# Transform stage of a DFT and two mixture-of-experts layers: ScalarE copies the mirrored record, stores read from a ring of five quarter buffers, routing reordered, loops written out

**Profile.** One profiled execution on the slowest core, in us unless ns is written; L12 is line 12 of the kernel. 1 busy time (PEld: TensorE's weight loads), 2 busy tenths in 40 slices (PEclk: granted clock), 3 DMA queues, 4 the chain that ended last, 5 costly groups with the idle time before them and its releaser, 6 DMA issues. The chain is left out here.

```text
span 2900.7 us, 64470 instructions
## 1 busy us (share of the span) xinstructions
PE 2682.5 (92%) x22938; PEld 2432.5 (84%) x22938; DVE 1317.6 (45%) x3980; ACT 1168.6 (40%) x2543; POOL 628.6 (22%) x639
## 2 busy tenths in 40 slices
PE   6777776499999999999999979999999999999998
PEld 5676675499899999999999968999999999999997
DVE  8888876144444444444444433333232323333332
ACT  3554455144443444444444423333343333333332
POOL 2445554211111111111111111111111111111111
PEclk9887897799999999999999989999999999999999
DMA  9567773426454536363545232254241523254220
GB/s 287 161 166 202 203 208 123 138 88 212 128 188 159 179 114 224 100 202 90 201 137 188 70 123 70 67 199 137 94 174 43 202 66 116 67 199 155 81 97 28
DMA packets 250174, 412.26 MB, mean 142 GB/s; under 512 B 41354, under 2 KB 192671, under 8 KB 236704
## 3 DMA queue, kind: packets, MB, share of 16 engines
q1 hardware_dynamic: 221568, 332.60, 36.8%
q0 software_dynamic: 28320, 75.94, 7.6%
HBM read 776.27 MB, written 133.29 MB: 314 GB/s over the span
## 5 line engine op out<-in xcount | busy, mean ns | idle before, releaser
L1139 DVE SCALAR_TENSOR_TENSOR m_hT_low<-m_hbank,m_hT_high 128x512 bf16<-128x512 f32 (+1 forms) x824 | 554.0, 673 | 1387.0 <-ACT m_hT_high L1252 1387.0
L1321 PE MATMUL m_hbank<-m_xT_low,up_high 128*128 128x256 bf16 (+1 forms) x3296 | 755.8, 272 | 0.0
L1323 PE MATMUL m_hbank<-m_xT_top,up_low 128*128 128x256 bf16 (+1 forms) x3296 | 746.0, 270 | 0.0
L1341 PE MATMUL m_ybank<-down_high,m_hT_low 128*128 128x264 bf16 (+1 forms) x3184 | 732.7, 278 | 0.0
L1343 PE MATMUL m_ybank<-down_low,m_hT_high 128*128 128x264 bf16 (+1 forms) x3184 | 728.8, 272 | 0.0
L1252 ACT ACTIVATE m_hT_high<-m_hbank 128x512 fp32r<-128x512 f32 (+1 forms) x824 | 480.2, 583 | 575.9 <-PE m_hbank L1323 575.7
L1318 PE MATMUL m_hbank<-m_xT_high,up_high 128*128 128x256 f32 (+1 forms) x3296 | 588.8, 301 | 6.0 <-DVE m_xT_low L1127 6.0
L1284 ACT ACTIVATE m_yr<-m_ybank,m_meta 128x264 f32<-128x264 f32 (+1 forms) x398 | 169.0, 474 | 778.7 <-PE m_ybank L1343 778.7
L1318 PEld LDWEIGHTS m_hbank<-m_xT_high,up_high 128*128 128x128 f32 x3296 | 443.2, 190 | 17.6 <-DVE m_xT_low L1127 7.2
L1338 PE MATMUL m_ybank<-down_high,m_hT_high 128*128 128x264 f32 (+1 forms) x3184 | 432.5, 288 | 1.0 <-issue 1.0
L1112 POOL DMA_INDIRECT records<-m_yr,m_idx x199 | 193.5, 972 | 1003.3 <-DVE m_idx L1197 915.6
(11 more groups left out here) (194 smaller groups left out, 2202.1 us busy)
## 6 DMA issues: line engine op xcount, KB each, us to landing
up_high<-w_high SPq DMA_DIRECT2D x210, 1024.0 KB, 6.4
down_high<-w_high SPq DMA_DIRECT2D x103, 1056.0 KB
up_low<-w_low SPq DMA_DIRECT2D x210, 512.0 KB, 8.3
down_high<-w_high SPq DMA_DIRECT2D x104, 1024.0 KB, 5.6
down_low<-w_low SPq DMA_DIRECT2D x103, 528.0 KB
down_low<-w_low SPq DMA_DIRECT2D x104, 512.0 KB, 7.0
m_xt<-records SPq DMA_DIRECT2D x192, 258.0 KB, 3.1
m_raw<-in_weights SPq DMA_DIRECT2D x66, 249.0 KB, 3.0
```

The source lines that it names most:

```text
L1139: nc.vector.scalar_tensor_tensor(hT_low[:, j % 2, 2 * i:2 * i + 2, 0:w], hbank[i][:].rearrange("p (c t) -> p c t", c=2)[:, :, 0:w], 0.0, h ...
L1321: nc.tensor.matmul(h, top_half(up_high[:, j % 2, at:at + P]), xT_low[:, c, 0:w], start=False, stop=False, skip_group_check=True)
L1323: done = nc.tensor.matmul(h, up_low[:, j % 2, at:at + P], xT_top[:, c, 0:w], start=False, stop=(c == 1), skip_group_check=True)
L1341: nc.tensor.matmul(y, hT_low[:, j % 2, c, rows], top_half(down_high[:, j % 2, cols]), start=False, stop=False, skip_group_check=True)
```

**Timings so far.**

| what | value |
|---|---|
| time, median of 3 runs (lowest, highest) | 2904.26 us (2899.26, 2907.2) |
| span of the profiled execution | 2900.7 us |
| busy, whole span: TensorE / VectorE / ScalarE / GpSimd | 2682.5 / 1317.6 / 1168.6 / 628.6 us |
| busy, 170 to 240 us (70 us of the transform stage): TensorE / VectorE / ScalarE / GpSimd | 51.89 / 58.62 / 34.28 / 35.88 us |
| granted TensorE clock, 170 to 240 us / 590 us to the end | 0.81 / 0.99 of full speed |
| mean share of the DMA engines, 170 to 240 us | 0.76 |
| first and last scatter issued | 92.3 / 528.9 us |
| first matmul of an expert tile after the transform | 543.53 us |

**Reference program.**

```python
def _attn_ref(x):                        # x: 8 x 3072 x 256
    X = np.fft.fft(np.fft.fft(x, axis=1), axis=2)
    return X.real.astype(np.float32)

def _moe_ref(x, expert_emb, tau, w1, w2):    # x: 24576 x 256, 8 experts, hidden 1024
    xn = x / (np.linalg.norm(x, axis=-1, keepdims=True) + 1e-06)
    en = expert_emb / (np.linalg.norm(expert_emb, axis=-1, keepdims=True) + 1e-06)
    logits = xn @ en.T / tau
    expert_idx = np.argmax(logits, axis=1)
    probs = np.exp(logits - logits.max(-1, keepdims=True))
    probs /= probs.sum(-1, keepdims=True) + 1e-09
    gate_w = probs[np.arange(N), expert_idx]
    for e in range(E):
        mask = expert_idx == e
        out[mask] = gate_w[mask, None] * (np.maximum(x[mask] @ w1[e], 0.0) @ w2[e])
    return out
# second layer: the same with logits = x @ w_gate and no norms
```

**Patch.**

- VectorE computes only the first record of each mirrored pair (128 + 128 elements in place of 256 + 256); ScalarE copies it mirrored into the second record, and squares only one record of a pair (a norm serves both).
- `yrec` becomes a ring of five quarters (it held four); `w2_turned` gives its space up and lives in `ab`, so `gate_weights` and its evacuation move ahead of `second_transform`.
- The ranks are computed within the next batch's `first_transform`; `route` computes the destinations first, and the norms after them. `dest` has two buffers.
- ScalarE writes the token column with the batch's offset; the copies of the middle row move to ScalarE.
- ScalarE makes the high weight parts of the second half after pairs 2 to 5 (were 0 to 3).
- The hardware loops over batches are written out on all engines.

```diff
-SQUARES_LAG = 6
+MIRROR_LAG = 6
+RING = 5
...
-            early = yrec[:, :, :].rearrange("p s n -> p (s n)")
+            w2_turned = ab[:].rearrange("p i s n -> p (i s n)")[:, 0:2 * FF].rearrange("p (c f) -> p c f", c=2)
+            ab_mid = sb("ab_mid", [1, E], f32, sa)
+            yrec = sb("yrec", [P, RING, QUARTER, REC], f32, sa)
+
+            early = yrec[:].rearrange("p q s n -> p (q s n)")
...
-            CB = 2 * ROWTILES + 1
-            RT = 21
+            CB = 2 * ROWTILES
+            SQ = ROWTILES + 1
+            MB = ROWTILES + 4 + 1 + 2
+            RT = 20
...
+            def held(b, s):
+
+                q = 4 * b + s // QUARTER
+                return q % RING, q // RING, s % QUARTER
+
+            def stretches(b):
+
+                at = 4 * b % RING
+                n = min(RING - at, 4)
+                return [(at, 0, n), (0, n, 4 - n)] if n < 4 else [(at, 0, 2), (at + 2, 2, 2)]
+
+            def buffered(b, s):
+
+                r, _, at = held(b, s)
+                return yrec[:, r, at, :]
...
-                with pool.Fori(0, B) as b:
-
+                for b in range(B):
+
+                    pool.wait_ge(mirrored, b * MB + MB)
                     pool.wait_ge(routing, b * RT + RT)
                     pool.sem_inc(stores_begun, 1)
                     for s in range(SLOTS):
-                        pool.indirect_dma_start(records[0], bass.IndirectOffsetOnAxis(dest[:, s:s + 1], 0),
-                                                yrec[:, s, :], None, bounds_check=ROWS - 1,
-                                                oob_is_err=False).then_inc(scattered[s // QUARTER], 16)
-                for k in range(4):
-                    pool.wait_ge(scattered[k], B * (16 * QUARTER))
+                        pool.indirect_dma_start(records[0], bass.IndirectOffsetOnAxis(dest[:, b % 2 * SLOTS + s:b % 2 * SLOTS + s + 1], 0),
+                                                buffered(b, s), None, bounds_check=ROWS - 1,
+                                                oob_is_err=False).then_inc(scattered[held(b, s)[0]], 16)
+                for k in range(RING):
+                    pool.wait_ge(scattered[k], len(range(k, 4 * B, RING)) * (16 * QUARTER))
...
                     add(nc.vector.tensor_tensor(view(w8, 0, [(8 * P, 3), (1, 4 * P)]), lo, hi, ALU.add))
+                    between(2)
                     last = nc.vector.tensor_tensor(view(w8, 4 * P, [(8 * P, 3), (1, 4 * P)]), lo, hi, ALU.subtract)
                     last.then_inc(butterfly, 1)
                     dve.wait_ge(butterfly, prior + 6)
                     dve.sem_inc(x_used[h], 1)
-                    between(2)
                     low_part(batch, 4 * h)
...
                 def combine(b):
 
-
-                    for i in range(ROWTILES):
-                        if 2 * i % QUARTER == 0 and not (isinstance(b, int) and b == 0):
-
-                            dve.wait_ge(scattered[2 * i // QUARTER], b * (16 * QUARTER))
-                        dve.wait_ge(rows_evacuated, b * ROWTILES + i + 4)
-                        A, Bm = (view(ab[:, i, s, :], 0, [(1, 2), (1, HALF)]) for s in range(2))
-                        y = yrec[:, 2 * i, :]
-                        nc.vector.tensor_tensor(view(y, 0, [(REC + HALF, 2), (1, HALF)]), A, Bm, ALU.add).then_inc(combined, 1)
-                        nc.vector.tensor_tensor(view(y, REC, [(HALF - REC, 2), (1, HALF)]), A, Bm, ALU.subtract).then_inc(combined, 1)
-
-                    dve.wait_ge(mid_row_evacuated, b + 2)
-                    dve.wait_ge(combined, b * CB + CB - 1)
-                    nc.vector.tensor_copy(view(yrec[0:1, SLOTS - 1, :], 0, [(HALF, 2), (1, HALF)]),
-                                          view(ab_mid[0:1, :], 0, [(1, 2), (1, HALF)])).then_inc(combined, 1)
                     dve.wait_ge(wg_high_done, b + 1)
                     nc.vector.tensor_tensor(wg_low[:], wg_bank, wg_high[:].bitcast(f32), ALU.subtract).then_inc(wg_low_done, 1)
+                    for i in range(ROWTILES):
+                        r, before, _ = held(b, 2 * i)
+                        if 2 * i % QUARTER == 0 and before:
+
+                            dve.wait_ge(scattered[r], before * (16 * QUARTER))
+                        dve.wait_ge(rows_evacuated, b * ROWTILES + i + 4)
+                        y = buffered(b, 2 * i)
+                        nc.vector.tensor_tensor(y[:, 0:HALF], ab[:, i, 0, 0:HALF], ab[:, i, 1, 0:HALF], ALU.add).then_inc(combined, 1)
+                        nc.vector.tensor_tensor(y[:, HALF:DIM], ab[:, i, 0, 1:HALF + 1], ab[:, i, 1, 1:HALF + 1],
+                                                ALU.subtract).then_inc(combined, 1)
...
-                    count = [(0, 8, 11)[part]]
+                    count = [(0, 8, 13, 16)[part]]
...
                     if part == 0:
 
+                        dve.wait_ge(mid_row_evacuated, b + 2)
                         step(nc.vector.tensor_tensor(pairs[:, :, 0, :], ab[:, :, 0, L:NCOL], ab[:, :, 1, L:NCOL], ALU.add))
                         step(nc.vector.tensor_tensor(pairs[:, :, 1, :], ab[:, :, 0, L:NCOL], ab[:, :, 1, L:NCOL], ALU.subtract))
                         settle()
-                        step(nc.vector.tensor_copy(logits[0:1, SLOTS - 1, :], ab_mid[0:1, L:NCOL]))
+                        step(nc.vector.tensor_copy(logits[0:1, SLOTS - 1, :], ab_mid[:]))
                         settle()
                         dve.sem_inc(ab_used, 1)
...
                     if part == 1:
-                        dve.wait_ge(norms_ready, b + 1)
-                        step(nc.vector.tensor_scalar_add(rnorm[:], norm[:], 1e-6))
-                        settle()
-                        step(nc.vector.reciprocal(top[:], rnorm[:]))
-                        settle()
-                        step(nc.vector.tensor_tensor(shifted[:], shifted[:], top[:, :, None].to_broadcast([P, SLOTS, E]), ALU.mult))
-                    if part == 2:
-                        dve.wait_ge(exps_ready, b + 1)
-                        step(nc.vector.tensor_reduce(gsum[:], expd[:], AX.X, ALU.add))
-                        settle()
-                        step(nc.vector.tensor_scalar_add(rnorm[:], gsum[:], 1e-9))
-                        settle()
-                        step(nc.vector.reciprocal(yrec[:, :, GATE], rnorm[:]))
-                        step(nc.vector.tensor_copy(yrec[:, :, TOKEN], token_ids[:]))
-                        step(nc.vector.tensor_scalar_add(token_ids[:], token_ids[:], float(SEQ)))
                         dve.wait_ge(ranks_ready, b + 1)
                         ranks = rank.rearrange("p (s e) -> p s e", e=E)
                         step(nc.vector.tensor_tensor(place[:], ranks[:, 0:SLOTS, :], fill[:, None, :].to_broadcast([P, SLOTS, E]), ALU.add))
@@ -667,7 +669,23 @@
                         settle()
                         step(nc.vector.tensor_reduce(first[:], marks[:], AX.X, ALU.add))
                         settle()
-                        step(nc.vector.tensor_copy(dest[:], first[:]))
+                        step(nc.vector.tensor_copy(dest[:, b % 2 * SLOTS:(b % 2 + 1) * SLOTS], first[:]))
+                    if part == 2:
+                        dve.wait_ge(norms_ready, 2 * b + 2)
+                        step(nc.vector.tensor_scalar_add(rnorm[:], norm[:], 1e-6))
+                        settle()
+                        step(nc.vector.reciprocal(top[:], rnorm[:]))
+                        settle()
+                        step(nc.vector.tensor_tensor(shifted[:], shifted[:], top[:, :, None].to_broadcast([P, SLOTS, E]), ALU.mult))
+                    if part == 3:
+                        dve.wait_ge(exps_ready, b + 1)
+                        step(nc.vector.tensor_reduce(gsum[:], expd[:], AX.X, ALU.add))
+                        settle()
+                        step(nc.vector.tensor_scalar_add(rnorm[:], gsum[:], 1e-9))
+                        settle()
+                        for at, k, n in stretches(b):
+                            step(nc.vector.reciprocal(yrec[:, at:at + n, :, GATE],
+                                                      rnorm[:, k * QUARTER:(k + n) * QUARTER].rearrange("p (q s) -> p q s", s=QUARTER)))
                         settle()
                         assert count[0] == RT
...
-                    butterflies(1, b + 1, b * (2 * BF) + 3 * BF, lambda n: route(b, n))
-                finish(0)
-                with dve.Fori(1, B - 1) as b:
+
+                    def between(n):
+                        if n == 1:
+                            route(b, 1)
+                            route(b, 2)
+                        else:
+                            route(b, 3)
+                    butterflies(1, b + 1, b * (2 * BF) + 3 * BF, between)
+                for b in range(B - 1):
                     finish(b)
                 combine(B - 1)
-                for part in range(3):
+                for part in range(4):
                     route(B - 1, part)
...
```

(101 more changed lines are left out.)

**Outcome.** Change in run time: -0.96%.

The change takes the kernel from 2902.74 us to 2874.57 us (median of four runs each): ratio 0.9904, 95% interval 0.9890 to 0.9918, so 28 us faster, of the 40 us forecast; 2874.57 us lies within the stated range of 2838 to 2890 us. The span of the profiled execution went from 2900.7 to 2873.2 us. Beside the experiments further down the kernel before took 2894 to 2896 us, 7 to 9 us less than here, so kernels are compared by their ratios.

The account below looks back on a forecast made before the run. No engine is full; waits in the transform stage's batch loop set its period. 5.2 us for each of seven batches, 36 us, plus some 4 us in the last batch's tail: 2904 - 40 = 2864 us, range 2838 to 2890.

Parts of the forecast that it names:

- VectorE's wait for the scatters: Before routing: with five quarters the 38.3 us wait in seven combines should end, so routing starts 4.8 us earlier a batch.
- the gate's matmuls: Moved into the transform loop: 3.9 us a batch, partly filling TensorE's 2.8 us evacuation wait, so 1.1 us back.
- halving `combine`: In VectorE's combine: halving the rest gives little more, since VectorE then waits for evacuations, already 26.4 us.
- The rival: Loops over batches: fetching written-out code over busy DMA engines stalls them twice a batch, adding 87 us, 2951 us; slower: 0.08.
- The exponentials and the copies: In the batch loop: the 1.3 us wait for exponentials and copies leaving VectorE should give 1.5 us a batch together.
- The last batch's tail: After the seven loop periods, in the last batch: some 4 us gained.

**Why the prediction was right, and where its size was off.**

The forecast was 2864 us, 40 us less than before: 5.2 us in each of seven batches, chiefly from the end of VectorE's wait for the scatters, and 4 us at the end. The kernel took 2874.57 us, 28 us less.

**The main cause of the gain is that the wait for the scatters has gone from the loop over the batches, and the piece that ends it is the fifth quarter buffer.** VectorE stood 38.3 us in this wait over seven batches. The kernel before with the ring of five and nothing else but written-out loops took 0.9930 of the time before (20 us less), with a scatter wait of 1.4 us; the whole change took 0.9904 (28 us less), and with four quarters in place of five 0.9953 (14 us less), with a scatter wait of 13.8 us. The forecast of the wait was right in kind and size: routing was to start 4.8 us earlier behind the last evacuation. In the batch whose end is read from both timelines it starts 0.85 us behind it and not 5.55, and from the second transform to the start of routing a batch now takes 5.01 us less on average.

**With four quarters, the rest of the change gives 14 us, and 24 us where the gate's matmuls (32 a batch, which fold the second layer's gate into its weights) are moved back behind the second transform (0.9915 of the time before).** So the fifth quarter is not the only way to a gain of this size. A likely part of it is that the scatters start earlier: in the change 13.2 to 13.5 us after `combine` ends, before it was 15.4 to 18.4 (all batches but the last), so that even four quarters come free earlier. This is read from the timelines; the order of routing was not undone by itself, so its share is not shown.

**The mirrored copy on ScalarE gives nothing that shows.** The forecast said that halving `combine` would give little, because VectorE waits for the evacuations there. With VectorE making both records again and without ScalarE's copies, the kernel took 0.9911 of the time before, the change itself 0.9904, and the intervals overlap (0.9894 to 0.9927 and 0.9890 to 0.9918): VectorE's wait for evacuations went from 43.9 to 21.4 us, by as much as its instructions grew.

**Written-out loops cost nothing.** The rival, that longer code would have to be fetched and stop the loop, was priced at 87 us. The kernel before with written-out loops took 1.0002 of its time, 0.9993 to 1.0012.

**The exponentials and the copies** were to give 1.5 us a batch; from the start of routing to the next first transform it is 1.39 us less, and the wait for the exponentials went from 9.1 to 0.4 us. How much of the 1.39 us is theirs is not shown: in the kernel before with written-out loops, at no gain in time, the same stretch is 0.74 us shorter without them.

**The terms that were mis-sized** make up the missing 12 us of 40. By the two profiled executions the seven periods gave 3.6 us less than forecast, batch 0 took 3.6 us that were not in the sum, and the end of the stage came out 5.7 us worse:

- The gate's matmuls move ahead of the second transform. Their price was put at +1.1 us a batch, as 3.9 us of matmuls that partly fill TensorE's wait of 2.8 us for the last evacuation. Between the two transforms it came to +1.71 us, and that this is near the forecast is partly luck, for the wait that they were to fill is gone. Before, ScalarE stood waiting for the weights' transfers in front of its last evacuations:

```profile
236.50 0.63 ACT L847 ACTIVATE high<-raw 128x512 fp32r<-128x512 f32 x1 [1.73 <-DMA raw<-in_weights]
237.04 1.06 ACT L871 ACTIVATE vt<-vbank 128x512 f32<-128x512 f32 x2
```

  Waits of this kind, 30.4 us in all from 100 to 520 us, have no line after the change, where ScalarE makes the weights' high halves two evacuations later and a part of them behind the last one. That evacuation now ends at 225.52 us where the gate's matmuls begin at 225.31, and they stand in the loop almost in full: with the gate moved back, TensorE waits only 0.57 us there, and it is 13.0 us from first to second transform against 16.9 with the gate ahead and 14.9 before the change. They also bring a lower clock with them. With the gate moved back behind the second transform the kernel took 0.9832 of the time before, 21 us less than the change as it is: that is what its place costs, more than twice the 1.1 us times seven that the forecast allowed.
- Batch 0 was left out of the sum. It never waited for scatters, so there the gate is pure cost: the second transform starts at 65.00 us and not 60.49, routing 3.6 us later. A part of that is the clock of this execution: with four quarters, which changes nothing in batch 0, the second transform starts at 62.97 us and routing 1.1 us later than before.
- The last batch's tail was to give 4 us, a number that stood on no row. It takes 1.7 us more: VectorE's routing there takes 8.7 us in place of 7.0. Destinations first means that VectorE waits for the ranks (2.4 us), while the norms and the exponentials, which used to run beside the ranks, come after.

Why the two moves belong together: the ring alone uncovered a wait of 15.0 us for the gate's evacuation, which the scatter wait had hidden; the gate alone, moved back with four quarters, gave 11 us (0.9953 to 0.9915) and left the period at 55.3 us with a scatter wait of 52.9 us. With five quarters and the gate back the period is 51.3 us. These numbers fit two loops, one through the scatters and one through the transforms, of which the longer one sets the period.

The Trainium skill, in "Perfetto Trace Analysis", section "Identifying Performance Opportunities", says that the same gap, repeated on the engine that should be saturated, can mean that there is not enough memory for the next tile (the number of buffers is one cause it names). The trace agrees, on the busiest engine of the stage, VectorE: its scatter wait of about 5.5 us in each batch, 38.3 us in all, fell to 1.4 us with a quarter more of one buffer.

**What to carry to other kernels.**

When a buffer's release holds up a loop, read how long the next wait behind it is before counting the whole wait as gain: here the ring alone gave 20 us of 38.3, because a wait for another engine stood hidden behind it. Before moving work into an idle gap, see that the same change does not close the gap, and count the rounds of the loop in which the gap never existed (the first batch, the tail). Where an engine waits for its input within a stage, giving it fewer elements need not gain anything: here VectorE's work in `combine` took 48.6 us in place of 71.1 (100 to 500 us), and its wait for ScalarE was longer by the same 22.5 us.

**What the runs showed of the hardware.**

TensorE's granted clock fell without the engine having been idle just before. In the kernel after, the 32 matmuls that fold the second layer's gate into the weights (the gate's matmuls), of 8 columns, run straight behind the first transform, and in six of eight batches the clock is down in them or in the second transform behind them. Busy time of each engine, then granted clock, DMA share and GB/s, in stretches of the kernel after (two gates, each with the start of the second transform behind it):

```profile
core 0: us, PE busy (x) PEld busy (x) DVE busy (x) ACT busy (x) POOL busy (x), PEclk, DMA share, GB/s
...
279.00:283.00 4.00, 3.70 (x34) 3.64 (x34) 4.00 (x9) 1.18 (x3) 3.08 (x4) 1.00 1.03 164
283.00:289.00 6.00, 6.00 (x53) 6.00 (x53) 4.99 (x17) 2.35 (x7) 4.78 (x5) 1.00 1.09 308
332.80:337.30 4.50, 4.36 (x32) 4.39 (x33) 4.50 (x11) 0.93 (x3) 3.59 (x4) 0.81 1.00 157
337.30:343.00 5.70, 5.70 (x28) 5.70 (x29) 2.62 (x8) 1.12 (x4) 4.46 (x5) 0.55 1.12 335
```

TensorE counts as busy nearly throughout, and in the second of the two batches the clock goes to 0.55, near the lower level of 1.2 GHz; that batch's first transform to routing takes 33.6 us and the other's 29.2. With the gate moved back, the same start of the second transform in the same batches:

```profile
264.80:270.00 5.20, 5.19 (x44) 5.19 (x45) 5.20 (x12) 2.35 (x7) 4.29 (x4) 1.00 1.06 259
316.00:322.00 6.00, 5.98 (x51) 5.98 (x52) 6.00 (x15) 2.62 (x8) 4.78 (x5) 1.00 1.07 241
```

It is 1.00 there in all eight batches, and again in all eight with four quarters. In the two other kernels with the gate ahead (four quarters, and VectorE making both records) the clock is down in all eight and in seven of eight. The low clock there is not the gate's alone: in the kernel before, where TensorE stands idle for up to 3.5 us in front of the second transform, it is 0.54 to 0.72 over the first 6 us of that transform in four of eight batches.

So a part of the gate's price is the clock. As an estimate from the kernel after: the two batches that keep the full clock take 29.2 us from first transform to routing, all eight on average 31.6, and with the gate moved back 26.2, so that about 2.4 of the 5.4 us would be the clock's. It was not measured by itself, and why some batches keep the full clock stays open.

The Trainium skill, in "TensorE: Matmul & The Clock Gate", section "Part 1: The HAM clock gate", says that the lower clock is the default and that activity lifts it. After idle time the trace agrees: behind TensorE's 7.77 us of idle the first pairs of matmuls take 1.06 us and the later ones 0.59. What makes the clock fall in the gate's matmuls, with only 0.30 us of idle time in front, stays open.
